# Clustered attention, rational FFN, soft MoE: operands moved between SBUF, PSUM and engines, and two stages joined

### What does this kernel compute?

```python
# q, k, v: (2, 8, 768, 64); centroids (8, 16, 64)
q_assign = argmax(normalised(q) @ normalised(centroids).T)      # per head; k_assign likewise
scores = where(q_assign == k_assign, q @ k.T / 8, -1e9)
attn = exp(scores - max(scores)); attn /= sum(attn) + 1e-9
x = (attn @ v), heads side by side                              # (1536, 512)

h = x @ w_in                                                    # (1536, 2048)
P = a0 + a1*h + a2*h**2 + a3*h**3
Q = 1 + |b0|*|h| + |b1|*h**2
x = (P / (Q + 1e-6)) @ w_out                                    # (1536, 512)

logits = x @ phi                                                # 32 slots, 4 for each of 8 experts
d = softmax over tokens(logits); slot_in = d.T @ x
slot_out = relu(slot_in @ w1[e]) @ w2[e]                        # F = 1024
out = softmax over slots(logits) @ slot_out
```

### Which lines change?

The low parts `lo` are computed by VectorE out of the PSUM bank of the transpose, in halves, and no longer by GpSimd out of SBUF; the high parts `hi` are copied by ScalarE out of the same bank, which therefore is held longer. The low halves of the weights (`w_lo`) go from VectorE to GpSimd. The sum of the probabilities stays in its PSUM bank, where VectorE forms the quotient; ScalarE no longer copies it. The indices and their minima in the argmax lie in PSUM. Attention and FFN are one block: the first four weight tiles of the FFN are loaded, and the first chunk of `x` is split, within the last step of attention. Buffers are laid out anew, so that what the FFN needs early doesn't overlap with attention.

```diff
+        cidx = misc[:, HALF:HALF + C]
+        cmin = misc[:, HALF + C:HALF + C + 4 * T]
+        def rawbank(r, n):
+            return sbank[n] if r == 0 and n < 3 else misc
...
 # GpSimd
-                def lo_part(r, x_):
-                    pool.wait_ge(hi_ready, 2 * r + x_ + 1)
...
-                    pool.tensor_tensor(lo[:, x_, :], raw[:, x_, :], hi[:, x_, :].bitcast(F32), ALU.subtract).then_inc(lo_ready, 1)
+                def w_lo(e):
+                    pool.wait_ge(wh_done, e + 1)
...
+                    pool.tensor_tensor(wsplit[:, e % WS, 1, :], wraw[:, e % WS, :], wsplit[:, e % WS, 0, :].bitcast(F32),
+                                       ALU.subtract).then_inc(wl_done, 1)
...
 # TensorE
-                    elif n >= 1:
-                        pe.wait_ge(raw_taken, n)
+                    elif r >= 1:
+                        pe.wait_ge(lo_ready, n)
...
                     if h == 0:
-                        pe.wait_ge(raw_taken, 4 * (r + 1))
+                        pe.wait_ge(lo_ready, 4 * (r + 1))
...
 # ScalarE
-                    act.copy(raw[:, x_, h * HALF:(h + 1) * HALF], misc[:, 0:HALF]).then_inc(raw_taken, 1)
-
-                def hi_part(r, x_):
...
-                    act.copy(hi[:, x_, :], raw[:, x_, :]).then_inc(hi_ready, 1)
+                    act.copy(raw[:, x_, h * HALF:(h + 1) * HALF], tile)
...
+                    act.copy(hi[:, x_, h * HALF:(h + 1) * HALF], tile).then_inc(hi_ready, 1)
...
-                    act.activation(zs[:, :], zbank[:, 0:HALF], ACT.Copy, bias=1e-9).then_inc(z_taken, 1)
-                    act.wait_ge(z_taken, g + 1)
-                    act.activation(zr[:, :], zs[:, :], ACT.Ln).then_inc(zr_step, 1)
+                    act.activation(zr[:, :], zbank[:, 0:HALF], ACT.Ln, bias=zeps[:, 0:1]).then_inc(zr_step, 1)
...
+                        if s == NP - 1 and u - 2 in range(KD):
+                            x_hi(act, 0, u - 2)
...
 # VectorE
+                def lo_part(r, x_, h):
+                    dve.wait_ge(hi_ready, 4 * r + 2 * x_ + h + 1)
...
+                    dve.tensor_tensor(lo[:, x_, h * HALF:(h + 1) * HALF], rawbank(r, 2 * x_ + h)[:, 0:HALF],
+                                      hi[:, x_, h * HALF:(h + 1) * HALF].bitcast(F32), ALU.subtract).then_inc(lo_ready, 1)
...
-                    dve.tensor_tensor(ze[:, :], zs[:, :], zr[:, :], ALU.mult).then_inc(ze_step, 1)
+                    dve.scalar_tensor_tensor(out=z, in0=z, scalar=zeps[:, 0:1], in1=zr[:, :],
+                                             op0=ALU.add, op1=ALU.mult).then_inc(ze_step, 1)
                     dve.wait_ge(ze_step, 2 * g + 1)
-                    dve.scalar_tensor_tensor(out=ze[:, :], in0=ze[:, :], scalar=2.0, in1=zr[:, :],
+                    dve.scalar_tensor_tensor(out=z, in0=z, scalar=2.0, in1=zr[:, :],
                                              op0=ALU.subtract, op1=ALU.mult).then_inc(ze_step, 1)
...
+                            if r is not None and r >= 1 and j == LO_AFTER and u - 1 in range(4):
+                                lo_part(r, (u - 1) // 2, (u - 1) % 2)
...
-                        if 0 <= s + 1 < NHALF // WS:
-                            for j in range(WS):
-                                if W_LO[j] == u:
-                                    w_lo(WS * (s + 1) + j)
+                        if s == NP - 1 and u - 3 in range(KD):
+                            x_lo(dve, 0, u - 3)
                 normalise(UNITS // T - 1)
-        with nc.Block() as block:
...
+                vector_ffn(dve)
 # SyncE, step of the last pair
+                    if s == NP - 1:
...
+                        for n in range(WR):
+                            load_wr(sp, n)
```

More of the change, by code:

```diff
@@ L74, in clustered_attention_rational_ffn_soft_moe @@
     WS = 4
-    W_HI = UN - WS - 1
-    W_LO = (UN - 3, UN - 2, UN - 1, UN - 1)
+    W_HI = (4, 6, 8, 9)
+    W_LO = (5, 7, 9, 10)
+    LO_AFTER = 0
     NEARLY = 4
     NRING = NEARLY + NCK + 1
+    GAP = 1120
     ctx = ExitStack()
@@ L138, in clustered_attention_rational_ffn_soft_moe @@
         spl = ExitStack()
+        wr = sb("wr", [P, WR, 2, 2, 512], F32R, spl)
         xhl = sb("xhl", [P, NCK, 2, KD, TOK], F32R, spl)
         spl.close()
+        web = sb("web", [P, KD * F2])
+        s3 = sb("s3", [3 * SLOTS, DM], F32R)
+        dsum = sb("dsum", [P, P])
+        rinv = sb("rinv", [P, 2, SLOTS])
+        small = sb("small", [P, 64])
+        rowm = sb("rowm", [1, P])
+        rowx = sb("rowx", [1, SLOTS])
+        lgN = sb("lgN", [P, TH, NCH, SLOTS])
+        dsh = sb("dsh", [P, TH, NCH, SLOTS])
+        dex = sb("dex", [P, TH, NCH, SLOTS])
+        cfl = sb("cfl", [P, TH, NCH, SLOTS])
+        sisb = sb("sisb", [P, DM])
+        gap = sb("gap", [P, GAP])
         wec = sb("wec", [P, NCK, KD * F2])
@@ L206, in clustered_attention_rational_ffn_soft_moe @@
         s_ready, exp_done, pv_done, psum_added = sem("s_ready"), sem("exp_done"), sem("pv_done"), sem("psum_added")
[L207 removed]
+        z_ready, o_taken, zr_step, ze_step, x_done, zeps_set = (sem(x_) for x_ in ("z_ready", "o_taken", "zr_step", "ze_step", "x_done", "zeps_set"))
+        cidx_set = sem("cidx_set")
         w_raw_in = [sem(f"w_raw_in{i}") for i in range(WS)]
@@ L283, in steps, with x_piece, out_chunk @@
                 yield s, (s if s >= 0 else None), (s + 1 if 0 <= s + 1 < NP else None), (s + 2 if s + 2 < NP else None)
+        x2bank = bank[0:TT]
+        hbank = [bank[5], bank[6], bank[4]]
+        assert KD == 4 and DM == TOK and NCK * TOK == B * S
+        def x_piece(n):
+            return divmod(KD + (n - 1) // 2, KD) if n % 2 == 1 and n <= 2 * KD * (NCK - 1) else None
+        def out_chunk(n):
+            c, F = divmod(n - LAG, FT)
+            return c if F == FT - 1 and c >= 0 else None
@@ new lines, in x_hi, with x_lo @@
+        def x_hi(act, c, kd):
+            if c == 0:
+                act.wait_ge(x_done, 2 * KD)
+            elif c == 1 and kd == 0:
+                act.wait_ge(x_done, UNITS // T)
+                for kept in w_kept:
+                    act.wait_ge(kept, 16 * (NHALF // WS))
+            act.copy(xhl[:, c, 0, kd, :], x[:, kd, c * TOK:(c + 1) * TOK]).then_inc(xh_done, 1)
+        def x_lo(dve, c, kd):
+            dve.wait_ge(xh_done, KD * c + kd + 1)
+            dve.tensor_tensor(xhl[:, c, 1, kd, :], x[:, kd, c * TOK:(c + 1) * TOK], xhl[:, c, 0, kd, :].bitcast(F32),
+                              ALU.subtract).then_inc(xl_done, 1)
@@ new lines, in sync_ffn @@
+        def sync_ffn(sp):
+            for n in range(WR, NU):
+                sp.wait_ge(g_used, n - WR + 1)
+                load_wr(sp, n)
+                if WR <= n < WR + 4 * NEARLY:
+                    L, j = divmod(n - WR, 4)
+                    load_ew(sp, L, (j,))
+                for c in range(NCK - 1):
+                    k0 = FT * (c + 1) + WR
+                    if k0 <= n < k0 + 4:
+                        sp.wait_ge(h_ready, FT * (c + 1))
+                        load_ew(sp, NEARLY + c, (n - k0,))
@@ new lines, in scalar_ffn, with from_h, rough, x2_out @@
+        def scalar_ffn(act):
+            def from_h(n):
+                h = hbank[n % HB][:, :]
+                act.wait_ge(h_ready, n + 1)
+                if n >= 2:
+                    act.wait_ge(hw_done, n - 1)
+                act.activation(ha[:, n % 2, :], h, ACT.Abs).then_inc(ha_done, 1)
+                act.wait_ge(ha_done, n + 1)
+                act.activation(hu[:, n % 2, :], ha[:, n % 2, :], ACT.Identity, bias=absb[:, 0:1],
+                               scale=absb[:, 1:2]).then_inc(hu_done, 1)
+                if n >= 2:
+                    act.wait_ge(t2_done, n - 1)
+                act.activation(ht[:, n % 2, :], h, ACT.Identity, bias=coef[:, 2:3], scale=coef[:, 3:4]).then_inc(t1_done, 1)
+            def rough(n):
+                act.wait_ge(hw_done, n + 1)
+                if n >= 2:
+                    act.wait_ge(gl_done, n - 1)
+                act.activation(hr[:, n % 2, :], hw[:, n % 2, :], ACT.Ln, bias=qconst[:, 0:1]).then_inc(ln_done, 1)
+                act.wait_ge(ln_done, n + 1)
+                act.activation(hr[:, n % 2, :], hr[:, n % 2, :], ACT.Exp, scale=-1.0).then_inc(r_done, 1)
+            def x2_out(c):
+                act.wait_ge(xl_done, KD * NCK)
+                for tt in range(0, TT, 2):
+                    act.wait_ge(x2_ready, (TT - 1) * c + tt + 1)
+                    act.copy(x2[:, c * TT + tt, :], x2bank[tt][:, :]).then_inc(x2_act, 1)
+            act.wait_ge(absb_set, 1)
+            for n in range(NU + LAG):
+                if n < NU:
+                    from_h(n)
+                    if x_piece(n) is not None:
+                        x_hi(act, *x_piece(n))
+                    rough(n)
+                if out_chunk(n) is not None:
+                    x2_out(out_chunk(n))
@@ new lines, in vector_ffn, with denominator, numerator, quotient @@
+        def vector_ffn(dve):
+            def denominator(n):
```

(111 more changed lines are left out.)

251 lines of the change are left out of this document (48 added, 203 removed).

### What did one profiled run look like?

How to read it: one execution, slowest core, us unless ns; L and a number is a source line. 1 busy time by engine, 2 the same in 40 slices (tenths; PEclk the granted TensorE clock), 3 DMA queues, 4 the chain that set the end, 5 groups by cost and what they waited for, 6 DMA issues and landing times. The chain is left out here.

```text
span 735.8 us, 8392 instructions
## 1 busy us (share of the span) xinstructions
PE 615.3 (84%) x2885; PEld 397.9 (54%) x2885; DVE 503.1 (68%) x777; ACT 359.6 (49%) x644; POOL 151.0 (21%) x90
## 2 busy tenths in 40 slices
PE   2468988888979879779769999999999999878745
PEld 1235454444535444334348888788888888733211
DVE  2475767676685767666549999999999999842002
ACT  4125544454555545346546666666657666421002
POOL 2015545464656545430000000000000000000000
PEclk9988989898998989899979999999999999999987
DMA  8998675573829182502056778776456755165984
GB/s 190 204 254 273 140 229 135 186 191 123 225 70 265 38 259 67 178 0 115 0 229 237 281 289 304 261 266 249 172 199 218 274 214 183 57 229 199 387 328 171
DMA packets 75881, 145.14 MB, mean 197 GB/s; under 512 B 31968, under 2 KB 42304, under 8 KB 69696
## 3 DMA queue, kind: packets, MB, share of 16 engines
q1 hardware_dynamic: 75840, 144.62, 61.2%
HBM read 101.81 MB, written 19.92 MB: 165 GB/s over the span
## 5 line engine op out<-in xcount | busy, mean ns | idle before, releaser
L629 ACT ACTIVATE pr<-bank 128x384 f32<-128x384 f32 x192 | 89.2, 489 | 155.6 <-PE bank L534 154.2
L751 DVE TENSOR_REDUCE pmax<-bank 128x1 f32<-128x384 f32 x192 | 103.8, 554 | 74.2 <-PE bank L511 73.5
L971 PE MATMUL bank<-xhl,wr 128*128 128x512 f32 x576 | 141.0, 395 | 8.6 <-DMA wr<-w_kept_dram 8.6
L971 PEld LDWEIGHTS bank<-xhl,wr 128*128 128x128 f32 x576 | 109.9, 191 | 32.7 <-DMA wr<-w_kept_dram 9.4
L982 PE MATMUL bank<-wr,gh 128*128 128x512 f32 x384 | 118.3, 389 | 0.0
L511 PE MATMUL bank<-ops 128*128 128x384 f32 x192 | 80.1, 425 | 42.9 <-DVE pmax L751 34.8
L534 PE MATMUL bank<-ops 128*128 128x384 f32 x384 | 107.8, 380 | 2.1 <-DMA ops<-mrow 2.1
L422 POOL TENSOR_TENSOR psm<-pr,psm 128x768 f32<-128x768 f32 x52 | 96.0, 1847 | 50.8 <-ACT pr L629 49.8
L534 PEld LDWEIGHTS bank<-ops 128*128 128x128 f32 x384 | 67.2, 200 | 63.0 <-issue 51.8
L548 PE MATMUL bank<-pr,vn 128*64 128x384 f32 x384 | 91.8, 560 | 4.0 <-ACT ou L635 4.0
L982 PEld LDWEIGHTS bank<-wr,gh 128*128 128x128 f32 x384 | 72.1, 188 | 14.9
(11 more groups left out here) (155 smaller groups left out, 692.1 us busy)
## 6 DMA issues: line engine op xcount, KB each, us to landing
wr<-w_kept_dram SPq DMA_DIRECT2D x48, 1024.0 KB, 4.8
w_kept_dram<-wsplit SPq DMA_DIRECT2D x32, 512.0 KB, 4.4
wea<-in_moe_w_dram SPq DMA_DIRECT2D x32, 512.0 KB, 6.0
wec<-in_moe_w_dram SPq DMA_DIRECT2D x24, 512.0 KB, 8.6
ops<-hi SPq DMA_DIRECT2D x48, 192.0 KB, 4.7
wraw<-in_moe_w_in_dram SPq DMA_DIRECT2D x16, 256.0 KB, 5.2
wraw<-in_moe_w_out_dram SPq DMA_DIRECT2D x16, 256.0 KB, 4.8
web<-in_moe_w_dram SPq DMA_DIRECT2D x8, 512.0 KB, 10.1
```

Of the source, the lines that this page charges most:

```text
L629: act.activation(pr[:, n % PR, head, :], sbank[e % SR][:, 0:HALF], ACT.Exp, scale=SCALE).then_inc(exp_done, 1)
L751: dve.tensor_reduce(pmax[:, idx // 2, idx % 2:idx % 2 + 1], mbank[n % 2][:, 0:HALF], AX.X, ALU.max).then_inc(mx_taken, 1)
L971: last = pe.matmul(hbank[n % HB][:, :], wr[:, n % WR, 0, w_, kd * P:(kd + 1) * P], xhl[:, c, x_, kd, :], start=(i_ == 0), stop=(i_ == len( ...
```

### How fast was the old version?

| quantity | value |
|---|---|
| profiled execution, time | 737.64 us |
| its span | 735.8 us |
| TensorE (PE) busy | 615.3 us, 84% |
| VectorE (DVE) busy | 503.1 us, 68% |
| ScalarE (ACT) busy | 359.6 us, 49% |
| GpSimd (POOL) busy | 151.0 us, 21% |
| 165 to 205 us (attention): PE, DVE, ACT, POOL busy | 34.54, 27.33, 19.90, 21.93 of 40 us |
| the same, granted TensorE clock | 0.91 |
| 390 to 630 us (FFN): PE, DVE busy | 238.35, 226.86 of 240 us |
| last attention product ends, first FFN product starts | 364.98 us, 373.54 us |

### What did the forecast say?

TensorE was taken to bound attention (34 of each 40 us), stopping where VectorE is late with maxima. 735 - 25 - 20 + 15 - 8 - 1 = 696 us, taken as 698 for short waits; range 684 to 714.

### Did it help?

New time over old: 0.947, so faster.

The changed kernel takes 697.39 us, the median of four runs (695.24 to 699.2). The kernel before, on the same chip, takes 736.0 us (733.26 to 739.94). The ratio is 0.947, with a 95% interval of 0.943 to 0.951. Its profiled execution has a span of 697.4 us.

A forecast was written before the change was run, and what follows sets the result against it.

The forecast's parts named there:

- short waits: In the total: short waits may stay, so 698 us was taken where the terms summed to 696.
- Stops and clock: Attention: 25 of 31 us of TensorE's waits for maxima go, and the low clock behind stops, 20 us in six steps.
- The held bank: Attention's transposes: bank held for two ScalarE copies and VectorE's subtraction, about 0.5 us in four units of seven steps, 15 us back.
- The start: Start of the kernel: may give 1 us.
- The handover: Attention to FFN: with weights loaded and split ahead, nearly all of the 8.56 us wait goes, 8 us.
- The strongest way to slower: Attention: held bank costs 1.5 us a unit, 42 in all, low clock stays: 744 us; chance of slower 0.03.

The follow-up runs named there:

- the first trace: The changed kernel, unedited, in its first profiled execution, set against the kernel before of 736.0 us; 697.39 us, ratio 0.947.

### Why was the prediction right, and where it missed?

The forecast was 698 us and 697.39 us was measured. The terms add up to 39 us, of which 2 us were held back for short waits, and 38.6 us were measured in the medians. Four of the five terms hold within about 4 us, and one had the wrong sign.

**The main cause** is that VectorE no longer comes late with the maxima at the start of a step. Two parts of the change do this: the quotient lies in PSUM, and the weights' low halves go to GpSimd. Put into the kernel before, with the weights' halves at earlier units of the step and nothing else, they bring it from 738.69 us to 693.9 us, 44.8 us, at least as much as the whole change saves. Alone, the quotient in PSUM brings 713.82 us and the weights on GpSimd, at the earlier units, 704.34 us.

**Stops and clock, forecast at 25 + 20 us.** Most of TensorE's waits for the row maxima were to go, and with the stop at each step's start the low clock behind it. TensorE's waits for the maxima fell from 31.3 us to 2.5 us, and the clock behind a step's start rose from 0.52 to 1.00. The two parts together measured 44.8 us where 45 had been forecast. How it works was right too: divisions with two SBUF inputs took 2.13 and 2.07 us beside GpSimd's sums and 0.56 us otherwise, and with one input in PSUM they take 0.55 to 0.61 us beside the same sums. With the quotient in PSUM alone, three unedited weight subtractions went from 1.88 to 3.53 us in the divisions' place. But the waiting for GpSimd isn't all: with the weights' subtractions taken off VectorE, the stop was gone (0.30 us) although the divisions still took 1.53 and 2.07 us. Amount and waiting add up in one queue. Whether it would have been enough to move these subtractions within VectorE's own queue wasn't tested.

**The held bank, forecast at 15 us back.** The PSUM bank of the transposes of q and k is held until ScalarE has copied it twice and VectorE has subtracted the low parts (`lo`) out of it; 0.5 us a unit was taken for that. The trace shows 17.4 us of TensorE's waits for `lo`. With the low and high parts made out of SBUF again, the low ones by GpSimd, the changed kernel takes 678.64 us, 18.8 us less; by the ratios to the kernel before, 0.920 and 0.947, it is nearer 20 us. The traces put 14.4 us of this into the seven steps behind the first maxima, which is the term as forecast, and 5.6 us into the start. So this part of the change costs, and the likely reason to move it, relief for GpSimd, isn't there: GpSimd carries 26.58 us in a step of 32.97 us without making anyone late.

**The start, forecast at 1 us gained.** This is the step that failed; the prediction gave no reason for its figure. The maxima of the first pair are done at 55.40 us and not at 50.34, 5.1 us later. The first product of maxima is even a little earlier (31.29 us against 31.66). But from there on each unit waits for `lo` as well, and the products don't leave the length that they have at the low clock: 0.69 us a product up to 53.6 us, where the kernel before has 0.45 us from 38.85 us on. With `lo` on GpSimd again the start is at 49.78 us. A held bank was priced in the full steps only, not where TensorE was coming out of a rest.

**The handover, forecast at 8 us.** With attention and FFN in one block, the FFN's first weights are loaded before attention ends. The wait for weights went from 8.56 us to none, and the first FFN products ran at full clock, 8.46 us in place of 11.15. With the meeting of all engines put back, and the loads behind it, the kernel takes 708.83 us against 699.72 us beside it, 9.1 us.

**What was left out.** The argmax's minima in PSUM weren't priced. Its comparison took 1672 ns (median) with both inputs in SBUF and takes 542 ns with one in PSUM; a full step is 0.95 us shorter in the kernel that has this besides the quotient, the weights on GpSimd and `lo` on GpSimd (32.97 against 33.92 us). That this comparison alone accounts for it wasn't tested.

**Luck in the total.** That the forecast came within 1 us is partly luck. The start missed by 6 us. The argmax and what else changed with it gave back about 3 us between the first and the eighth maxima (233.15 against 236.33 us in the two kernels just compared), and the handover gave 1 to 3 us more than its 8 us (9.1 us in the medians, 11.2 us in the first trace).

**The strongest way to slower** that the prediction named was a bank held for 1.5 us a unit with a clock that stays low. The waits per unit were 0.6 us in the full steps, and 1.3 us at most at the one unit where VectorE also divides; the clock stayed at 1.00, and a product of maxima took 0.33 to 0.45 us there. The mechanism did show, but only in the start.

### What carries over to other kernels?

Look for operations of VectorE with two SBUF inputs that last two or three times as long while GpSimd works: an input that already lies in PSUM can stay there. Move only one operand or one operation at a time and look at which unedited operation inherits the wait. And before an operation moves into the time in which a PSUM bank is held, count who waits for that bank: here 0.55 us of VectorE work four times a step and a longer hold, meant as relief for an engine that had time to spare, cost 18.8 us.

### What did the runs show of the hardware?

VectorE and GpSimd: an operation of VectorE with both inputs in SBUF took up to 2.13 us beside GpSimd's additions and 0.56 us without them; with one input in PSUM it took 0.55 to 0.61 us beside the same additions. Two additions of GpSimd took 3.93 and 4.08 us beside them.

TensorE's clock, stop by stop. After the stops of 3.3 us in the kernel before the granted clock was 0.52 over the next 7 us, the low level of 1.2 GHz for nearly all of it; with the quotient alone in PSUM, after one of 1.95 us, it was 0.73 over 6.3 us; after one of 1.87 us in the changed kernel's FFN 0.63 over 4.6 us; after the short waits of the changed kernel's full steps (up to 1.27 us) it stayed at 1.00, 2.4 GHz. The length of a stop doesn't decide alone. A wait of 1.8 us for the last `negm` left the clock at 1.00 in the changed kernel (303 to 310 us), but at 0.72 over the next 6 us in the same kernel with `lo` on GpSimd, and at 0.70 with only the quotient in PSUM and the weights on GpSimd. By an estimate from the first figures (7 us at 0.52), some 3.4 us of each 6.7 us lost at a step's start were the clock's.

Not expected: the record of the granted clock can read full speed while the products run at half. These are windows of the changed kernel's start:

```profile
31.00:45.00 14.00, 11.56 (x31) 6.47 (x32) 8.83 (x18) 3.63 (x9) 0.00 (x0) 1.00 1.00 237
45.00:56.00 11.00, 7.95 (x21) 3.34 (x20) 7.70 (x16) 2.83 (x6) 4.99 (x4) 1.00 1.04 221
```

The clock column says 1.00, yet a product of maxima takes 0.69 us there and 0.45 us behind a wait or 0.34 us without one later, and three transposes 0.84 or 0.90 us against 0.49. In the kernel before, the same product takes 0.69 us behind a stop, with a recorded clock of 0.52. The length of a product is the surer sign here. The Trainium skill, page "TensorE: Matmul & The Clock Gate", section "Seeing it yourself", likewise warns that the clock's trace events aren't to be fully trusted; the lengths of 0.69 us under a recorded 1.00 agree.
